# The last expert's tiles added into the output by indirect adding transfers, behind gathers bounded at a tile

## The edit

Both gathers now stand behind the store of the last tile ahead of the last expert. The second leaves out the slots of the last expert, whose index is made too large (past `bounds_check`). The output blocks are stored, and after all twelve are in place, the tiles 24 to 30 are added to rows of the output by indirect adding DMAs straight from the tile's buffer; slots that are padding or belong to another expert get an index past the bounds. For this the results are kept in the STG buffers instead of YSB, a zero row is put ahead of the token rows (padding slots now fetch it, and an index of zero tells them), and VectorE computes the two lists of indices in small steps after its work on the first tile. The loops over tiles on ScalarE and VectorE end at tile 28, and the last three tiles are written out.

```diff
@@ yr, padding
-        yr_t = yr.rearrange("(t p) d -> p t d", p=P)
+        yr_t = yr[1:N + 1, :].rearrange("(t p) d -> p t d", p=P)
+            sp.dma_start(yr[0:1, :], ZERO[0:1, :]).then_inc(ys_zeroed, 16)
-            pool.iota(PCOL[:, :], pattern=[[0, 1]], base=0, channel_multiplier=1,
+            pool.iota(PCOL[:, :], pattern=[[0, 1]], base=1, channel_multiplier=1,
@@ buffers
+        def rows_of(i):
+            at = i % STAGE if isinstance(i, int) else bass.ds(i, 1)
+            return STG[:, at, :] if isinstance(i, int) else STG[:, at, :].rearrange("p o d -> p (o d)")
@@ gpsimd
                     pool.wait_ge(tx_ready, 1)
+                    pool.wait_ge(ys_stored, 16)
                     fetch(STAGE)
...
             for i in range(STAGE + 1, TILES):
                 pool.wait_ge(tx_ready, i - STAGE + 1)
+                pool.wait_ge(ys_stored, 16 * (i - STAGE + 1))
                 fetch(i)
-            pool.wait_ge(sorted_ready, 1)
-            before_last = pool.value_load(ENDS[0:1, E - 2:E - 1], min_val=1, max_val=TILES)
+            pool.wait_ge(sorted_ready, 2)
+            before_last = pool.value_load(BEFORE[0:1, 0:1], min_val=LAST0, max_val=TILES)
             wait_apart(pool, nil_ready, (ys_stored, before_last * 16))
             for t in range(NT):
                 pool.indirect_dma_start(GA[:, t, :], None, ys,
                                         bass.IndirectOffsetOnAxis(ap=SLOTS[:, 0, t:t + 1], axis=0))\
                     .then_inc(first_gathered, 16)
-            real = pool.value_load(ENDS[0:1, E - 1:E], min_val=1, max_val=TILES)
-            wait_apart(pool, nil_ready, (ys_stored, real * 16))
             pool.wait_ge(first_gathered, 16 * NT)
             for t in range(NT):
                 pool.indirect_dma_start(GA[:, t, :], None, ys,
                                         bass.IndirectOffsetOnAxis(ap=SLOTS[:, 1, t:t + 1], axis=0),
+                                        bounds_check=TILES * P - 1, oob_is_err=False,
                                         compute_op=ALU.add).then_inc(gathered[t], 16)
+
+            pool.wait_ge(out_stored, 16 * NT)
+            for i in range(LAST0, TILES):
+                pool.wait_ge(ysb_ready, i + 1)
+                pool.indirect_dma_start(out, bass.IndirectOffsetOnAxis(ap=IDXS[:, i:i + 1], axis=0),
+                                        STG[:, i % STAGE, :], None, bounds_check=N - 1, oob_is_err=False,
+                                        compute_op=ALU.add).then_inc(rows_added, 16)
@@ sync, end
             sp.wait_ge(out_stored, 16 * NT)
+            sp.wait_ge(rows_added, 16 * (TILES - LAST0))
@@ scalar
             def store_tile(i):
                 act.wait_ge(ysb_ready, i + 1)
-                act.dma_start(ys_t[i], YSB[:, :]).then_inc(ys_stored, 16)
+                at_least(act, ys_stored, i * 16)
+                act.dma_start(ys_t[i], rows_of(i)).then_inc(ys_stored, 16)
@@ vector
-            then(dve.tensor_tensor(RB[1][:, :], SF[:, 0, :], SF[:, 1, :], ALU.max))
-            dve.tensor_copy(SLOTS[:, 1, :], RB[1][:, :]).then_inc(sorted_ready, 1)
+            then(dve.tensor_scalar(ENDF[:, :], RC[1][:, E - 2:E - 1], float(LAST0), None, ALU.max))
+            then(dve.tensor_copy(BEFORE[:, :], ENDF[:, :]))
+            dve.tensor_tensor(SB2[2][:, :], SF[:, 0, :], SF[:, 1, :], ALU.max).then_inc(sorted_ready, 1)
...
             def y_part(i):
                 dve.wait_ge(tile_done, i + 2)
-                at_least(dve, ys_stored, i * 16)
-                dve.tensor_scalar(YSB[:, :], Y2[:, :], WSL[:, bass.ds(i, 1)], None, ALU.mult).then_inc(ysb_ready, 1)
+                dve.tensor_scalar(rows_of(i), Y2[:, :], WSL[:, bass.ds(i, 1)], None, ALU.mult).then_inc(ysb_ready, 1)
...
+            then(dve.tensor_scalar(BOUND[:, :], ENDF[:, :], float(P), None, ALU.mult))
+            then(dve.tensor_scalar(SB2[0][:, :], SB2[2][:, :], BOUND[:, :], AWAY, ALU.is_ge, ALU.mult))
+            then(dve.tensor_tensor(SB2[1][:, :], SB2[2][:, :], SB2[0][:, :], ALU.add))
+            then(dve.tensor_copy(SLOTS[:, 1, :], SB2[1][:, :]))
+            then(dve.tensor_copy(IXV[:, :], IDX[:, 0:TILES]))
+            then(dve.tensor_scalar(IXB[0][:, :], IXV[:, :], 0.0, AWAY, ALU.is_equal, ALU.mult))
+            then(dve.tensor_scalar(IXB[1][:, :], STEPS[:, 0:TILES], ENDF[:, :], AWAY, ALU.is_lt, ALU.mult))
+            then(dve.tensor_tensor(IXB[2][:, :], IXB[0][:, :], IXB[1][:, :], ALU.max))
+            then(dve.scalar_tensor_tensor(out=IXB[3][:, :], in0=IXV[:, :], scalar=-1.0, in1=IXB[2][:, :],
+                                          op0=ALU.add, op1=ALU.add))
+            dve.tensor_copy(IDXS[:, :], IXB[3][:, :]).then_inc(sorted_ready, 1)
```

More of the change, by code:

```diff
@@ L67, in build @@
     SHIFT = P.bit_length() - 1
+    AWAY = 2.0 ** 20
+    LAST0 = TOPK * N // P
     ctx = ExitStack()
@@ L139, in build @@
         THL = sb("THL", [P, FC, P], F32R, room)
-        YSB = sb("YSB", [P, DM], F32, room)
         STG = sb("STG", [P, STAGE, DM], F32, room)
@@ L221, in build @@
         ENDS = sb("ENDS", [P, E], I32)
+        IXV = sb("IXV", [P, TILES], F32)
+        IXB = [sb(f"IXB{n}", [P, TILES], F32) for n in range(4)]
+        IDXS = sb("IDXS", [P, TILES], I32)
+        BOUND = sb("BOUND", [P, 1], F32)
+        SB2 = [sb(f"SB2{n}", [P, NT], F32) for n in range(3)]
+        ENDF = sb("ENDF", [P, 1], F32)
+        BEFORE = sb("BEFORE", [P, 1], I32)
         room = ExitStack()
@@ L345, in build @@
         out_stored = sem("out_stored")
+        rows_added = sem("rows_added")
         block = ctx.enter_context(nc.Block())
         out_v = out.rearrange("(t p) d -> t p d", p=P)
-        yr_t = yr.rearrange("(t p) d -> p t d", p=P)
+        yr_t = yr[1:N + 1, :].rearrange("(t p) d -> p t d", p=P)
         ys_t = ys.rearrange("(t p) d -> t p d", p=P)
@@ L821, in h_part @@
                     act.activation(h_half(THH, k), th_half(k), ACT.Copy).then_inc(hh_ready, 1)
-            act.wait_ge(ys_zeroed, 16)
+            act.wait_ge(ys_zeroed, 32)
             def store_tile(i):
                 act.wait_ge(ysb_ready, i + 1)
-                act.dma_start(ys_t[i], YSB[:, :]).then_inc(ys_stored, 16)
+                at_least(act, ys_stored, i * 16)
+                act.dma_start(ys_t[i], rows_of(i)).then_inc(ys_stored, 16)
             def step(i, first=False, last=False):
@@ L838, in _ @@
             step(0, first=True)
-            with act.Fori(1, TILES - 1) as i:
+            with act.Fori(1, STAGE) as i:
                 step(i)
-            step(TILES - 1, last=True)
+            for i in range(STAGE, TILES):
+                step(i, last=i == TILES - 1)
             store_tile(TILES - 1)
@@ L1028, in bc @@
                 return ap.rearrange("p (t o) -> p t o", o=1).to_broadcast([P, NT, n])
-            dve.wait_ge(ys_zeroed, 16)
+            dve.wait_ge(ys_zeroed, 32)
             xl, xn = LG[:, :, 0:E], LG[:, :, E:2 * E]
@@ L1170, in _ @@
             dve.wait_ge(wsl_ready, 1)
-            with dve.Fori(1, TILES - 1) as i:
+            then(dve.tensor_scalar(BOUND[:, :], ENDF[:, :], float(P), None, ALU.mult))
[9 more added lines that the diff above has]
+            dve.tensor_copy(IDXS[:, :], IXB[3][:, :]).then_inc(sorted_ready, 1)
+            with dve.Fori(1, STAGE) as i:
                 step(i)
-            step(TILES - 1, last=True)
+            for i in range(STAGE, TILES):
+                step(i, last=i == TILES - 1)
             y_part(TILES - 1)
@@ L1560 @@
     slots = 2 * n + (e - 1) * 128
-    args.append(nc.dram_tensor("token_rows", (n, dm), f32, kind="Internal").ap())
+    args.append(nc.dram_tensor("token_rows", (n + 1, dm), f32, kind="Internal").ap())
     args.append(nc.dram_tensor("result_slots", (slots, dm), f32, kind="Internal").ap())
```

## The program it belongs to

```python
# x: 1536 x 512, E = 8 experts, F = 1024
top2 = np.argpartition(-noisy_logits, 2, axis=1)[:, :2]
top2_w = ...            # softmax over the two
out = np.zeros((N, D), dtype=np.float32)
for e in range(E):
    for k in range(2):
        mask = top2[:, k] == e
        h = np.maximum(x[mask] @ w1[e], 0.0)
        out[mask] += top2_w[mask, k, None] * (h @ w2[e])
```

## The kernel as it stood

| what | value |
|---|---|
| median of 3 runs | 993.43 us |
| profiled execution, time | 993.18 us |
| its span | 991.3 us |
| PE busy | 925.2 us (93%) |
| DVE busy | 422.0 us (43%) |
| ACT busy | 351.3 us (35%) |
| POOL (GpSimd) busy | 488.6 us (49%) |
| granted TensorE clock, mean | 0.97 |
| 31 stores of a result tile, issue to landing, median | 2.1 us |
| 12 stores of the output, issue to landing, median | 4.6 us |

### Profiler output for the unedited kernel

One profiled execution on the slowest core, in us unless ns is written; L12 is line 12 of the kernel. 1 busy time (PEld: TensorE's weight loads), 2 busy tenths in 40 slices (PEclk: granted clock), 3 DMA queues, 4 the chain that ended last, 5 costly groups with the idle time before them and its releaser, 6 DMA issues.

```text
span 991.3 us, 14928 instructions
## 1 busy us (share of the span) xinstructions
PE 925.2 (93%) x5123; PEld 779.6 (79%) x5123; DVE 422.0 (43%) x706; ACT 351.3 (35%) x653; POOL 488.6 (49%) x248
## 2 busy tenths in 40 slices
PE   3999999999999999999999739999999999999994
PEld 1888888898878887788777628888888888888883
DVE  3889999899932232223222461222222222222211
ACT  1778777887832222112111302222222222222210
POOL 1564465544368000000019239896939398894215
PEclk8899999999999999999999859999999999999997
DMA  8655657556463001000021421572323225332419
GB/s 221 167 141 157 161 134 185 128 139 144 135 238 130 1 1 43 1 0 32 12 104 67 159 96 55 153 272 84 130 93 120 104 109 192 107 116 71 122 41 256
DMA packets 47297, 114.52 MB, mean 116 GB/s; under 512 B 5313, under 2 KB 5313, under 8 KB 47233
## 3 DMA queue, kind: packets, MB, share of 16 engines
q1 hardware_dynamic: 36016, 87.92, 29.3%
q0 software_dynamic: 5168, 14.42, 5.7%
q10 hardware_dynamic: 6048, 11.27, 3.0%
HBM read 65.89 MB, written 22.54 MB: 89 GB/s over the span
## 4 chain that ended last, share of the span: by engine, by line
PE 78%; POOL 5%; DMA 4%; DVE 4%; SPq 3%; issue 2%; ACT 2%; POOLq 0%; DVEq 0%; ACTq 0%
PE H L1481 6%; PE H L1482 6%; PE H L1483 6%; PE Y L1502 5%; PE Y L1504 5%; PE Y L1503 5%; PE HP L1332 4%; PE HP L1334 4%; PE HP L1333 4%; PE O L1236 4%; PE PT L1222 4%; PE YP L1352 4%; PE YP L1354 4%; PE YP L1353 4%; DMA KB<-OHK 3%; SPq L415 3%
## 5 line engine op out<-in xcount | busy, mean ns | idle before, releaser
L532 POOL TENSOR_TENSOR W<-RAW,NIL 128x2048 fp32r<-128x2048 f32 (+1 forms) x44 | 145.0, 3294 | 244.4 <-DMA RAW<-in_w_dram 244.3
L573 POOL TENSOR_TENSOR W<-RAW,W 128x2048 fp32r<-128x2048 f32 (+1 forms) x44 | 184.7, 4198 | 3.5
L959 DVE TENSOR_TENSOR HP<-HP,SG 128x512 f32<-128x512 f32 x48 | 33.6, 700 | 166.6 <-ACT SG L754 166.6
L1481 PE MATMUL H<-W,TXH 128*128 x248 | 100.5, 405 | 1.8 <-DVE TXL L1145 1.8
L1502 PE MATMUL Y<-W,THH 128*128 x248 | 100.0, 403 | 2.0 <-DVE THL L1151 2.0
L869 DVE TENSOR_TENSOR PLO<-PT,PHI 128x512 fp32r<-128x512 f32 x144 | 96.6, 685 | 6.8 <-ACT PHI L704 4.3
L821 ACT ACTIVATE THH<-TH 128x512 fp32r<-128x512 f32 x62 | 33.8, 597 | 182.2 <-DVE YSB L1157 175.0
L1482 PE MATMUL H<-W,TXH 128*128 x248 | 97.8, 394 | 0.0
L1483 PE MATMUL H<-W,TXL 128*128 x248 | 97.6, 394 | 0.0
L1504 PE MATMUL Y<-W,THL 128*128 x248 | 97.5, 393 | 0.0
L1503 PE MATMUL Y<-W,THH 128*128 x248 | 97.1, 392 | 0.0
(11 more groups left out here) (218 smaller groups left out, 1894.2 us busy)
## 6 DMA issues: line engine op xcount, KB each, us to landing
RAW<-in_w_dram SPq DMA_DIRECT2D x32, 1024.0 KB, 9.9
result_slots<-ZERO SPq DMA_DIRECT2D x1, 7936.0 KB, 23.3
result_slots<-YSB ACTq DMA_DIRECT2D x31, 256.0 KB, 2.1
RAW<-in_w_in_dram SPq DMA_DIRECT2D x4, 1024.0 KB, 5.9
RAW<-in_w_out_dram SPq DMA_DIRECT2D x4, 1024.0 KB, 6.2
QF<-in_qt_dram SPq DMA_DIRECT2D x8, 384.0 KB, 5.5
KF<-in_kt_dram SPq DMA_DIRECT2D x8, 384.0 KB, 3.1
VF<-in_vt_dram SPq DMA_DIRECT2D x8, 384.0 KB, 5.5
```

Source lines behind the costliest of these rows:

```text
L532: pool.tensor_tensor(out, src, nil.to_broadcast(shape), ALU.add).then_inc(done, 1)
L573: pool.tensor_tensor(W[:, bass.ds(part + WPART + off, size)], RAW[slot * 2 + which][:, bass.ds(off, size)], W[:, bass.ds(part + off, size) ...
L1481: pe.matmul(hp, TXH[:, d, :], wh, start=(d == 0), stop=False)
```

## Measured

Run time went down by 0.53%.

The changed kernel took 988.3 us, the median of 5 runs (985.36 to 989.58), the kernel before 993.43 us (991.43 to 995.79, 5 runs). The ratio is 0.9947, with a 95% interval of 0.9933 to 0.996: 5.1 us faster. The table and the timelines are of one profiled execution of each kernel; that of the changed kernel took 989.58 us, the longest of its five runs, so the two spans lie only 3.5 us apart.

A forecast was written before the change was run, and what follows sets the result against it. The end was taken as bound by GpSimd's queue and its DMA, hardly TensorE. Tile 30's scaling at 979.44 us plus its transfer's start, issue and landing put the end near 984 us, 7.3 us earlier; forecast 986 us, range 983 to 990.5.

The forecast's parts named there:

- this mechanism: At the kernel's end: gain is the tail of gathers and stores less one exposed, empty adding transfer; end 7.3 us earlier.
- The times of the moved work: Under the last tiles: adding gathers about 931 to 953 us, stores landed about 962, tiles 24 to 28 issued about 972.
- the end of the sum: After tile 30's scaling at 979.44 us: transfer start 0.3 us, issue 1.9, landing 2 to 5; end near 984 us.
- the small VectorE steps fall into its idle time ahead of the second tile: Early in the kernel: the additional small VectorE steps fit idle time before the second tile; no size given.
- the later reuse of the buffers holds up nothing: In the tile loop: the later slot reuse, like the zero row, holds up nothing; no size given.
- the rival: At the end: seven adding transfers occupy GpSimd's queue or DMA rings until 996 us, time near 998 us; slower 0.04.

## Review

### Why the prediction came out as it did

**The main cause.** The kernel became 5.1 us faster (993.43 to 988.3 us) because twelve adding gathers and the stores of the output moved from behind the last real tile (960.71 to 991.3 us) to under TensorE's last tiles (gathers 932.35 to 954.33 us). In their place only one short tail is exposed: in the profiled executions 7.7 us from the last scaling to the end instead of 11.9 us, which is 4.2 us; how the remaining 0.9 us of the medians' difference arose no profile shows. When the gathers alone were held back again to the last real tile's store, with the adding transfers kept, the kernel took 1010.81 us (one run). The forecast had this mechanism, the direction and the range (983 to 990.5 us) right.

**The times of the moved work were right.** The prediction had the adding gathers issued at 931 to 953 us, the stores landed by about 962 us and the transfers of tiles 24 to 28 issued by about 972 us; they came at 932.35 to 954.33, by 962.10 and by 971.17 us. It called the last tile's transfer the only exposed one, which it was.

**The step that failed is the end of the sum.** The prediction put the end of the program at that transfer's landing, near 984 us. It landed at 983.6 us, but the span ended at 987.8 us. That the landing came so close was in part luck: the last tile was scaled 0.65 us later than assumed, the transfer started 0.80 us behind it instead of 0.3 us, and it landed 2.7 us from its start, where the sum had about 4.3 us (979.74 to 984 us). A term was missing. A drain closes each engine's part of the program, and the end waits for GpSimd's. In every variant of the changed kernel it ended about 5 us behind GpSimd's last instruction. It ended 5.2 us behind the adding transfer's issue (982.44 to 987.6 us), 5.1 us behind that of a plain one (977.77 to 982.9 us), and took 5.06 us behind a mere wait for the last tile. With this transfer left out and that wait kept, the kernel took 985.46 us, against 992.76 us for the kernel before on the same chip; with the wait left out too, so that the drain ran beside the last tile, 982.51 us, against 992.05 us. And the kernel before, with nothing but one late wait put at the end of GpSimd's queue, took 996.99 us instead of 992.05 us. The change put an instruction that has to wait for the last tile at the end of the queue whose closing is slow (in the same profile VectorE's drain took 0.8 us and ScalarE's 0.15 us). That took back about 4 us of the gain (SyncE had seen the last landing at 983.7 us, and the span ended at 987.8 us).

**Why the time still fell into the range.** From the last scaling to the end the prediction had 4.6 us (979.44 to 984 us), and 7.7 us were measured. The median was 2.3 us over the forecast of 986 us, and the profiled execution, at 989.58 us, 0.9 us below the range's upper end. The range was wide enough for the missing term; the sum didn't have it.

**That the small VectorE steps fall into its idle time ahead of the second tile failed.** They stood behind the second tile's split, in the 5 us of idle time ahead of the third's. The ten steps need about 2 us, but an operation of 12 elements took 4.46 us and one of 31 elements 4.14 us, each to the end of a GpSimd split of the weights, and TensorE stood 1.28 us for the third tile. With the steps moved 14 us ahead, the stretch from the second tile's split to tile 1's scaling took 25.5 us instead of 27.1 (25.6 us before the change). The held-up steps fit what the Trainium skill states (SBUF — State Buffer, "SBUF: two separate sides"): VectorE and GpSimd share a port pair as an exclusive lock for a whole instruction, for VectorE's operations in a two-port mode or with two inputs in SBUF. The trace agrees: the ends match to 0.05 us (609.79 and 609.77, 615.79 and 615.74), and in the run without the last adding transfer and its wait an operation with two SBUF inputs, `tensor_tensor`, was held up too and took 4.46 us. In which mode the other two ran no view shows. Of four other profiled kernels with the steps in the late place two lost 0.9 and 1.4 us in this stretch and two nothing, so this is up to 1.6 us an execution and not a fixed term. The claim that the later reuse of the buffers holds up nothing came true. From tile 1's scaling to that of tile 29 it took 341.9 us before (626.53 to 968.46) and 342.1 us after (628.57 to 970.69).

**The price of the rival.** The slower outcome (998 us) needed the seven adding transfers into the output to be long. They took 1.9 us each to issue, like the adding gathers (1.86 us), and six of them were hidden; that rival fell.

**What stays open.** What GpSimd's drain does in its 5 us no run shows; the runs show when it ends. In the profile before the change the drain ended at 991.1 us, 8.4 us behind the last gather's issue (982.71 us) and not 5; the DMA engines were full there until 990 us. No run tells whether that stretched it.

### What to carry to other kernels

Work out when each queue ends, and not only when the last transfer lands: here GpSimd's closing drain took 4.6 to 5.2 us from its last instruction, hidden as long as that instruction came early, and worth 4.9 us in an otherwise unchanged kernel. So let GpSimd's part of the last stage go first, and let another queue wait for the end. A transfer that can't touch anything is best left out, but only where that is known: in this input tile 30 is padding, and in another it may hold rows, so the 982.51 us are what the early end is worth and not the time of a kernel for every input. Accumulating transfers have to stay on GpSimd by the Trainium skill (DMA: Bandwidth & Descriptors, "SWDGE vs HWDGE vs iDMA"), which no run here tried otherwise; so it is their last one that needs the early place. And small VectorE operations that are put beside long GpSimd instructions may take what is left of the GpSimd instruction (up to 4.6 us here) instead of their 0.2 us, and are to be budgeted so.

### What the runs showed that was not expected

- Three of the seven adding transfers move nothing: tile 24's, which lies ahead of the last expert (the first gathers wait for the last such tile and start behind its store), and those of tiles 29 and 30, all padding. They landed 2.7 to 2.8 us from their start, the four others 4.4 to 5.2 us. Only tile 30's was exposed.
- An indirect transfer whose indices all lie past the bounds isn't free: 1.55 us of issue, 2.7 us from its start to its landing, and 144 packets that move no data (the DMA queues from 980 to 988 us of the changed kernel; queue, kind, packets, MB, share):

```profile
q0 software_dynamic: 144, 0.00, 0.9%
```

- TensorE's granted clock may fall to its lower level (0.50, 1.2 GHz) behind the same 2 us in which TensorE waits for the last tile's operands, or stay at 2.4 GHz. In windows of 2 us (us, busy us of each engine and instructions, clock, DMA share, GB/s), before the change:

```profile
969.00:971.00 2.00, 0.29 (x3) 0.05 (x1) 0.94 (x3) 1.08 (x2) 1.70 (x2) 1.00 1.09 235
971.00:973.00 2.00, 1.69 (x6) 1.44 (x7) 0.56 (x1) 0.00 (x0) 1.70 (x2) 0.83 1.08 305
973.00:975.00 2.00, 2.00 (x6) 1.51 (x6) 0.00 (x0) 0.00 (x0) 1.70 (x2) 0.50 1.10 277
```

and after it:

```profile
971.00:973.00 2.00, 0.53 (x5) 0.29 (x3) 0.95 (x2) 1.08 (x2) 0.92 (x2) 1.00 0.85 189
973.00:975.00 2.00, 1.42 (x6) 1.23 (x7) 0.78 (x2) 0.00 (x0) 0.80 (x1) 1.00 0.16 46
```

  From the start of tile 29's scaling to that of tile 30's it took 10.2 us in the first (968.46 to 978.69) and 8.65 us in the second (970.69 to 979.34). Of the eight profiled kernels three show the lower level here (10.2 us), five don't (8.6 to 8.7 us). Before the change these 1.6 us were off the path; since the change the last tile sets the end, and they count. In the five profiled kernels whose gathers weren't held back the last scaling ended between 975.9 and 980.1 us; the times lie 4.2 us apart (985.36 to 989.58 us), but those of the kernel before do as well (991.43 to 995.79 us), so what spreads them isn't shown.
